# Retention, top-capacity routing and a gated feed-forward layer on one core: bfloat16 routing tables, first one-hot columns in two halves, 58 fillers

**Profiler page.** How to read it: one execution, slowest core, us unless ns; L and a number is a source line. 1 busy time by engine, 2 the same in 40 slices (tenths; PEclk the granted TensorE clock), 3 DMA queues, 4 the chain that set the end, 5 groups by cost and what they waited for, 6 DMA issues and landing times.

```text
span 1073.5 us, 20171 instructions
## 1 busy us (share of the span) xinstructions
PE 1029.4 (96%) x7186; PEld 960.5 (89%) x7186; DVE 704.0 (66%) x1880; ACT 326.2 (30%) x622; POOL 122.6 (11%) x149
## 2 busy tenths in 40 slices
PE   8999728999999999999999999999999999999995
PEld 7888618989999999999999999999999999999995
DVE  4777778788678657765776577667765677554211
ACT  3222144412342234223332333223322341334110
POOL 4323301045200110010101010001001100110001
PEclk9999958999999999999999999999999999999998
DMA  9989765304230414132413232233214231423000
GB/s 204 211 211 224 170 201 155 111 4 140 77 116 21 128 55 134 39 89 79 131 58 89 79 119 70 61 106 109 80 48 120 89 99 40 128 70 117 2 1 29
DMA packets 197356, 107.69 MB, mean 100 GB/s; under 512 B 81936, under 2 KB 182800, under 8 KB 197264
## 3 DMA queue, kind: packets, MB, share of 16 engines
q1 hardware_dynamic: 193424, 93.94, 31.6%
q0 software_dynamic: 3840, 12.59, 3.7%
HBM read 88.41 MB, written 18.09 MB: 99 GB/s over the span
## 4 chain that ended last, share of the span: by engine, by line
PE 95%; DVE 3%; issue 1%; DMA 1%; POOL 0%; DVEq 0%; ACT 0%; POOLq 0%
PE bank L1382 21%; PE bank L1384 21%; PE bank L1383 21%; PE bank L1475 6%; PE bank L1476 6%; PE bank L1474 6%; PE bank L660 2%; PE bank L730 2%; PE bank L726 2%; PE bank L686 1%; PE bank L1329 1%; PE bank L693 1%; PE bank L740 1%; PE bank L638 1%; PE bank L707 1%
## 5 line engine op out<-in xcount | busy, mean ns | idle before, releaser
L1382 PE MATMUL bank<-h2h,resident 128*128 128x384 f32 x768 | 261.2, 340 | 0.0
L1384 PE MATMUL bank<-h2h,resident 128*128 128x384 f32 x768 | 257.9, 336 | 0.0
L1383 PE MATMUL bank<-h2l,resident 128*128 128x384 f32 x768 | 257.3, 335 | 0.0
L1382 PEld LDWEIGHTS bank<-h2h,resident 128*128 128x128 f32 x768 | 144.3, 188 | 2.9
L1383 PEld LDWEIGHTS bank<-h2l,resident 128*128 128x128 f32 x768 | 144.3, 188 | 2.9
L1384 PEld LDWEIGHTS bank<-h2h,resident 128*128 128x128 f32 x768 | 144.1, 188 | 0.0
L885 ACT ACTIVATE ring<-ring_raw 128x512 fp32r<-128x512 f32 x192 | 117.7, 623 | 54.7 <-DMA ring_raw<-in_moe_w_out_dram 43.1
L1202 DVE TENSOR_TENSOR pf<-bank,gate 128x384 f32<-128x384 f32 x96 | 53.5, 557 | 116.0 <-PE bank L1384 108.1
L1211 DVE TENSOR_TENSOR ring<-ring_raw,ring 128x512 fp32r<-128x512 f32 x192 | 128.7, 696 | 0.0
L909 ACT ACTIVATE ph<-pf 128x384 fp32r<-128x384 f32 x96 | 50.4, 525 | 257.5 <-DVE pf L1202 257.5
L1206 DVE TENSOR_TENSOR pl<-pf,ph 128x384 fp32r<-128x384 f32 x96 | 55.4, 577 | 56.8 <-ACT ph L909 56.8
(11 more groups left out here) (195 smaller groups left out, 1660.2 us busy)
## 6 DMA issues: line engine op xcount, KB each, us to landing
ring_raw<-in_moe_w_dram SPq DMA_DIRECT2D x128, 256.0 KB, 3.1
ring_raw<-in_moe_w_out_dram SPq DMA_DIRECT2D x64, 256.0 KB, 2.9
qraw<-in_q_dram SPq DMA_DIRECT2D x24, 256.0 KB, 4.1
kraw<-in_k_dram SPq DMA_DIRECT2D x24, 256.0 KB, 4.3
vraw<-in_v_dram SPq DMA_DIRECT2D x24, 256.0 KB, 4.4
xrows<-xrow SPq DMA_DIRECT2D x96, 64.0 KB, 2.1
xlaid<-xg SPq DMA_DIRECT2D x7, 768.0 KB, 4.5
zg<-xlaid SPq DMA_DIRECT2D x28, 192.0 KB, 4.2
```

Of the source, the lines that this page charges most:

```text
L1382: nc.tensor.matmul(ps, wh, xhi, start=start, stop=False)
L1383: nc.tensor.matmul(ps, wh, xlo, start=False, stop=False)
L1384: return nc.tensor.matmul(ps, wl, xhi, start=False, stop=stop)
```

**Starting point.**

| what | value |
|---|---|
| time, median of 3 runs | 1074.85 us (1074.84 to 1074.94) |
| the profiled execution: own time, span | 1075.28 us, 1073.5 us |
| busy: PE, VectorE (DVE), ScalarE, GpSimd | 1029.4, 704.0, 326.2, 122.6 us |
| chain that ended last, by engine | PE 95%, DVE 3%, issue 1%, DMA 1% |
| PE busy in 130 to 140 us, in 155 to 160 us | 1.88 of 10 us, 0.19 of 5 us |
| PE busy in 280 to 1000 us | 720.0 of 720 us |
| granted TensorE clock, mean of the span; 140 to 168 us | 0.979; 0.50 |
| row loads of the first gather, issue to landing, shortest, median and longest of three | 3.6, 4.0, 5.0 us |
| PE's waits from 174 us on | 0.9 us on `xl` at the start of the first round, 0.2 us more in all the rest |

**Computes.**

```python
def _moe_ref(x, w_gate, w1, w2):               # x: the output of the retention layer, 3072 x 512
    logits = x @ w_gate                        # 3072 tokens x 8 experts
    order = np.argsort(-logits.flatten())
    for idx in order:                          # greedy: best (token, expert) pairs first
        tok, e = (int(idx) // E, int(idx) % E)
        if assigned[tok] >= 0 or counts[e] >= cap:     # cap = N // E = 384
            continue
        assigned[tok] = e
        counts[e] += 1
    for e in range(E):
        mask = assigned == e
        h = np.maximum(x[mask] @ w1[e], 0.0)
        out[mask] = h @ w2[e]

def _moe2_ref(x, w_gate, w_val, w_out):
    gate = 1.0 / (1.0 + np.exp(-(x @ w_gate)))
    val = x @ w_val
    return (gate * val @ w_out)

def reference(...):
    x = attn_out ...                           # _attn_ref: retention with decay, 4 x 8 heads x 768 steps x 64
    x = _moe_ref(x=x, **moe_kwargs)
    return _moe2_ref(x=x, **moe2_kwargs)
```

**Patch.** Nine small tables of the routing become bfloat16 instead of float32. For the first expert, the one-hot columns and the slot numbers are made in two halves of 12 tiles each, and TensorE may begin the products of the first half while VectorE makes the second; later rounds make them whole, as before. The fillers between those products and the first turning go from 44 to 58.

```diff
-        wide = sb("wide", [P, E, U], F32)
+        wide = sb("wide", [P, E, U], BF16)
-        top = sb("top", [P, 2, U], F32)
+        top = sb("top", [P, 2, U], BF16)
-        is_above = sb("is_above", [P, U], F32)
-        is_on = sb("is_on", [P, U], F32)
-        fits = sb("fits", [P, U], F32)
+        is_above = sb("is_above", [P, U], BF16)
+        is_on = sb("is_on", [P, U], BF16)
+        fits = sb("fits", [P, U], BF16)
-        filled = sb("filled", [P, E], F32)
+        filled = sb("filled", [P, E], BF16)
-        priority = sb("priority", [P, E], F32)
+        priority = sb("priority", [P, E], BF16)
...
             def make_onehot(i):
-                if not (isinstance(i, int) and i == 0):
-                    dve.wait_ge(h_done, EVACUATED * i)
                 if isinstance(i, int) and i == 0:
                     for c in range(C):
                         dve.wait_ge(xrow_stored[c], STORED * (B + 1))
-                nc.vector.tensor_tensor(onehot[:, :, :], ...).then_inc(onehot_ready, 1)
-                nc.vector.tensor_tensor(slot_ids[:, :, :, :], ...).then_inc(onehot_ready, 1)
+                    parts = 2
+                else:
+                    dve.wait_ge(h_done, EVACUATED * i)
+                    parts = 1
+                n = U // parts
+                for part in range(parts):
+                    tiles = slice(part * n, part * n + n)
+                    nc.vector.tensor_tensor(onehot[:, tiles, :], ...).then_inc(onehot_ready, 1)
+                    nc.vector.tensor_tensor(slot_ids[:, tiles, :, :], ...).then_inc(onehot_ready, 1)
...
-                    pe.wait_ge(onehot_ready, 2 * (i + 1))
+                    pe.wait_ge(onehot_ready, 2 if i == 0 else 2 * (i + 2))
                     if isinstance(i, int) and i == 0:
                         for t in range(U):
+                            if t == U // 2:
+                                pe.wait_ge(onehot_ready, 4)
                             last = nc.tensor.matmul(PS_R[0:QUAD, 0:2 * BLOCKS], onehot[:, t, :], ...)
...
-            keep_busy(44)
+            keep_busy(58)
             transpose_x()
```

More of the change, by code:

```diff
@@ L1132, in make_onehot @@
                         dve.wait_ge(xrow_stored[c], STORED * (B + 1))
[L1133 to L1136, removed]
+                    parts = 2
[5 more added lines that the diff above has]
+                    tiles = slice(part * n, part * n + n)
+                    nc.vector.tensor_tensor(onehot[:, tiles, :], column[:, :].unsqueeze(1).to_broadcast([P, n, QUAD]),
+                                            rank_low[:, tiles].unsqueeze(2).to_broadcast([P, n, QUAD]), ALU.is_equal).then_inc(onehot_ready, 1)
+                    nc.vector.tensor_tensor(slot_ids[:, tiles, :, :], in_block[:, tiles, :].unsqueeze(2).to_broadcast([P, n, 2, BLOCKS]),
+                                            member_id[:, tiles, :].unsqueeze(3).to_broadcast([P, n, 2, BLOCKS]), ALU.mult).then_inc(onehot_ready, 1)
             def close():
```

**Effect.** New time over old: 1.0017, so close to no change.

| kernel | median, us | lowest to highest, runs | ratio, 95% interval |
|---|---|---|---|
| before | 1075.19 | 1074.31 to 1075.95, 22 | |
| with the change | 1076.95 | 1075.57 to 1079.07, 22 | 1.0017 (1.0011 to 1.0022) |

The change makes the kernel 1.8 us slower. The profiled execution of the changed kernel has a span of 1076.3 us, 2.8 us over that of before. Its own time is 1078.09 us, so it is one of the longer ones, and its differences are larger than those of the medians.

What follows compares the result with a forecast made beforehand. The end moves only if round 0 starts earlier, behind the first expert's serial routing. Savings of 0.42, 0.35 and 0.4, less 0.15, make about 1.0 us; with free fillers 0.9 is gained: 1074.1 us, range 1073.1 to 1075.2.

Steps and rivals of the forecast that it cites:

- the one-hot products end 1.0 us earlier: First expert's routing, before round 0: faster table operations and half-hidden one-hot products together end the products about 1.0 us earlier.
- land at about 169.85: Gather before round 0: its rows, which landed at 170.76 us, were to land at about 169.85.
- Tables all in bfloat16: First expert's routing on VectorE: three reductions over experts save 0.42 us, four products of tables about 0.35 together.
- those with an innermost broadcast: First expert's routing: operations whose innermost operand is broadcast (wide, choice) were expected to stay unchanged.
- Two halves: First expert's 24 one-hot products, 0.81 us: half hidden takes 0.4 off, less some 0.15 for two more VectorE instructions.
- The 14 fillers: TensorE before the first turning: with an early clock rise, held likeliest, fillers end near 169.0 us and cost nothing.
- Nothing changes in the later rounds: From 174.4 us to the end: TensorE runs without a pause and VectorE has slack, so bfloat16 tables change nothing.
- The sum for the change without its side effect: Whole kernel: products about 1.0 us earlier, 0.9 us gained if the fillers cost nothing, 1074.1 us predicted.

**Why the prediction was wrong.**

**The main cause.** The bfloat16 tables are smaller, and the large SBUF buffers behind them moved down by 576 bytes, from a multiple of 256 bytes to a remainder of 192. From then on the DMA engines spent 77.2 us per MB in the first 125 us instead of 68.8. With 576 unused bytes put back, and all else of the change kept, the kernel took 1074.23 us against 1076.95. The kernel before, moved by 192 bytes and otherwise untouched, took 1078.17 us against 1075.24; moved by 256 bytes, 1075.42. The remainder costs 2.7 to 2.9 us and the change wins 1.0, which leaves the measured 1.8.

**The step that failed.** The prediction let the first round start earlier by what the edited instructions save, with the start of the routing, the length of every other operation and the time of the transfers taken over from the old trace: the one-hot products end 1.0 us earlier, so the rows "land at about 169.85". What the new table sizes do to the addresses behind them, and so to the transfers, stood at nothing, and no reason was given. It measured 2.7 to 2.9 us. In the profiled execution of the changed kernel the routing began 0.46 us later, the gather was issued 1.27 us later and not 1.0 earlier, and its first third took 6.45 us from issue to landing instead of 4.95. The 16 DMA engines were already 89% busy in the first 125 us of the profile before, a sign that dearer transfers would be felt.

**How a DMA cost became a routing cost.** In that execution the loads of the last early weights came late, so GpSimd split them between 132.2 and 136.4 us, while VectorE made the first keys. Operations of 0.18 and 0.33 us there took 1.12 and 1.08, and ended within 0.2 us of GpSimd's subtractions; in all 1.98 us were lost, and none with the 576 bytes put back. The kernel before, moved by 192 bytes, lost 0.96 us in the same way. The Trainium skill, page "SBUF — State Buffer", section "Who interferes with whom", says that a VectorE operation that runs in a mode with both ports, or that has two SBUF inputs while the GpSimd operation reads SBUF, and GpSimd block each other for a whole instruction. The traces do not show the mode, but they agree with the blocking, and in both directions: GpSimd operations that began beside VectorE's two-input operations took 1.39 and 0.81 us where they otherwise took 1.27 and 0.61.

**Tables all in bfloat16 take 0.77 us off the chain of the first routing: right.** From the first routing operation to the one-hot columns it took 29.86 us before and 28.85 with the 576 bytes put back. Less the 0.14 us stall of before, the tables give about 0.87. Reductions went from 0.61 to about 0.47 us and the products from 359 to 258 ns, while those with an innermost broadcast stayed, as foretold.

**Two halves give 0.25 us: nearly right.** From the first one-hot operation to the fillers it took 2.42 us before and 2.25 with the halves, 0.17 less.

**The 14 fillers cost nothing because the clock rises early and they end before the rows land: right for the time, not for the reason.** The 58 were to take about 6.1 us; with the 576 bytes put back they took 6.94, though the clock did rise early, at 166.14. The turning of the first third began right behind them, at 168.97, with no wait for rows. They cost nothing because the second third of the rows came only at about 170.3. With 44 in place of 58 that kernel took 1074.55 us against 1074.23.

**Nothing changes in the later rounds: right.** From round 0 to the end it was 899.1 us before and after, though weight loads were dearer there too (55.6 us of engine time per MB for 53.3): TensorE was busy for 881.8 of 882 us in both, so the loads stayed hidden.

**The sum for the change without its side effect: right at the median, in part by luck.** 1074.1 us was predicted and 1074.23 measured with the 576 bytes put back. The ratio is 0.9992 with a 95% interval of 0.9983 to 1.0001, so the gain of 1.0 us is only just at the edge of what the timing can tell. The steps of the profiled execution show the routing shorter by 1.17 us, as foretold with the stall of 0.14. But they also show a start of the routing 0.73 us earlier than before, which nobody foretold, and a gather longer by 0.46. The kernel before, moved by 256 bytes, had this longer gather too, so it is no work of the change. Whether the earlier start is one stays open: it is 0.4 to 0.7 us between the two profiles of the change at the old addresses and the two of the kernel before on multiples of 256 bytes. The range to 1075.2 had no room for the 2.7 us of the addresses.

Left open: which remainders other than 192 cost, and how much of the loss is in each place in a typical execution. The kernel before, moved by 192 bytes, lost 0.94 us in the retention stage, 0.97 in the routing and 0.73 in the gather against the one moved by 256, in one profile of each; the changed kernel lost 0.5, 1.8 and 1.5 against the kernel before with the foretold gain of 1.0 taken off, in one of its longer executions.

**What to carry to other kernels.**

When a diff resizes any SBUF tensor, work out where the buffers behind it go, and keep the SBUF addresses of DMA transfers in small pieces on multiples of 256 bytes, by an explicit pad (as here) or by placing small tables behind large ones (not tried). The runs tried remainders of 0 and 192 and show the cost for destinations; sources in SBUF moved along and were not told apart. Where a change touches no transfer, compare the DMA engines' time per MB before and after all the same: it is one division, and it found this cause before any experiment. A VectorE operation that grows until a GpSimd instruction ends is waiting for GpSimd, although the profile lists it as busy.

**What the runs showed of the hardware that had not been expected.**

- Address alone, with the same bytes and the same instructions: 68.4 to 68.8 us of DMA engine time per MB on multiples of 256 bytes (four kernels, the one moved by 256 bytes among them), 77.0 and 77.2 at a remainder of 192 (two kernels), all in the first 125 us. Small pieces pay most: with loads of 0.24 KB pieces alone it is 71.8 to 71.9 against 88.7 and 90.6, and transfers in pieces of 3.3 KB show no difference.
- Off the boundary the times also scatter more: 3.5 us between lowest and highest with the change, 3.0 in the kernel moved by 192 bytes; 1.1 us in that moved by 256 and in the change at the old addresses with 58 fillers. The change at the old addresses with 44 fillers scatters by 3.9 us, so the address is not the only reason for scatter.
- TensorE's granted clock rose from 1.2 to 2.4 GHz (0.5 to 1.0 in the rows) neither at a fixed time nor at a fixed delay after TensorE's work began: from the first one-hot product it took 5.9 us before and 5.4 to 5.8 in four others, but 3.8 in the change at the old addresses with 44 fillers, whose work up to that point was the same as in that with 58 (5.4).
